# Separate leads for attention, scan and stores on the feed-forward blocks, and the sequence state summed by VectorE in SBUF

### What does this kernel compute?

```python
scale = np.minimum(mag, 0.999) / (mag + 1e-06)          # mag = |a|
a_re_n, a_im_n = (a_re * scale, a_im * scale)
for t in range(S):
    S_re, S_im = (ar * S_re - ai * S_im + kv, ar * S_im + ai * S_re)   # kv = outer(k_t, v_t)
    y[:, :, t] = np.einsum('bhd,bhde->bhe', q[:, :, t], S_re)
x = y.transpose(0, 2, 1, 3).reshape(B * S, H * D)       # 3072 x 384
h = x @ w_in                                            # 384 -> 2048
g = np.where(h >= 1, h, np.where(h <= -1, 0, (h + 1) ** 2 / 4))
x = g @ w_out                                           # 2048 -> 384
xn = x / rms(x) * rms_g
out = (silu(xn @ w_gate) * (xn @ w_val)) @ w_out2       # 384 -> 1536 -> 384
```

### What does the change do?

All plans become lists of pieces that carry their own lead: a piece with lead 1 works for the next step's tokens, 2 or 3 for the steps behind it. TensorE gets a plan of its own; the last chunk's y goes from slot 12 to the head of slot 13. VectorE scales the first chunk's q and k in slot 12 instead of 14 of the step before their use, the second chunk's in slot 15 of that step instead of slot 1 of the next, and the third's in slot 2 instead of 4; the first blocks of a scan begin one step before the rest of it. The update of the state no longer adds the old state on TensorE with a matmul with the identity: the new part alone is made in PSUM, and VectorE adds it to the state in SBUF (before, ScalarE copied the sum out). The steps begin at -4, the prologue's own work on the first half is in the plans, and the splitting and loading of the weights is spread anew over the steps ahead of the first.

```diff
 SP_PLAN = {
-    0: [("store", 1), ("q", 2)],
-    2: [("v", 1)],
-    3: [("qT", 1), ("kT", 1)],
-    4: [("store", 2), ("q", -3)],
-    6: [("y", 0)],
-    7: [("v", 2), ("kT", 2)],
-    9: [("y", 1)],
-    10: [("qT", 2)],
-    11: [("k", -3), ("y", 2), ("store", -3), ("qT", -3)],
-    14: [("kT", -3), ("v", -3)],
-    15: [("q", -2)],
+    0: [("store", 2, 1)],
+    1: [("v", 2, 1)],
+    3: [("kT", 2, 1)],
+    5: [("q", 0, 2), ("y", 0, 1), ("y", 1, 1)],
+    6: [("qT", 2, 1)],
+    7: [("y", 2, 1), ("q", 1, 2)],
+    9: [("store", 0, 2)],
+    11: [("kT", 0, 2)],
+    12: [("qT", 0, 2)],
+    13: [("store", 1, 2), ("q", 2, 2), ("v", 1, 2)],
+    14: [("v", 0, 2)],
+    15: [("kT", 1, 2), ("k", 3), ("qT", 1, 2)],
 }
 
-
-KT_AT = (1, 5, 9)
+PE_PLAN = [
+    ["d0", "d12", "up"],
+    ["d0", "d12", ("kt", 0, 1), "up", ("a", 0, 0, 1), ("a", 0, 1, 1)],
+    ["d0", "d12", "up"],
+    [("y", 0, 1), ("st", 0, 1), "d0", "d12", "up"],
+    ["d0", "d12", ("kt", 1, 1), "up", ("a", 1, 0, 1)],
+    [("a", 1, 1, 1), "d0", "d12", "up"],
+    ["d0", "d12", "up", ("y", 1, 1), ("st", 1, 1)],
+    ["d0", "d12", "up"],
+    ["d0", "d12", "up"],
+    ["d0", "d12", ("kt", 2, 1), "up"],
+    ["d0", "d12", "up", ("a", 2, 0, 1)],
+    ["d0", "d12", ("a", 2, 1, 1), "up"],
+    ["d0", "d12", "up"],
+    [("y", 2, 1), "d0", ("st", 2, 1), "d12", "up"],
+    ["d0", "d12", "up"],
+    ["d0", "d12", "up"],
+]
 
 DVE_PLAN = [
-    ["lo", ("carry",), ("block", 1), "g"],
-    [("block", 2), "lo", ("qk", 1), ("block", 3), "g"],
-    [("mask", 0, 0), ("block", 4), "lo", ("mask", 0, 1), ("block", 5), ("block", 6), "g"],
+    ["lo", "g", ("block", 4, 2), ("mask", 0, 0, 1), ("mask", 0, 1, 1)],
     ["lo", "g"],
-    ["lo", ("block", 7), ("block", 8), ("qk", 2), "g", ("block", 9)],
-    [("block", 10), ("block", 11), "lo", ("block", 12), "g"],
-    ["lo", ("mask", 1, 0), ("block", 13), "g", ("mask", 1, 1), ("block", 14), ("block", 15), ("totals",)],
-    ["lo", ("level", 0), "g", ("level", 1), ("xlo", 0)],
-    ["lo", ("level", 2), ("level", 3), ("level", 4), "g", ("power_in",), ("apply", 0)],
-    ["lo", ("mask", 2, 0), "g"],
-    [("apply", 1), "lo", ("mask", 2, 1), "g"],
-    [("apply", 2), "lo", "g"],
-    [("scale", 0), "lo", ("power",), "g", ("scale", 1)],
-    ["lo", ("scale", 2), ("xlo", 1), ("invert", 0), "g", ("invert", 1)],
-    [("kk",), "lo", "g", ("qk", 0)],
-    ["lo", ("xlo", 2), ("normalise",), "g"],
+    [("block", 5, 2), ("qk", 2, 1), "lo", "g", ("block", 6, 2), ("state", 0, 1), ("block", 7, 2)],
+    [("block", 8, 2), "lo", ("block", 9, 2), "g", ("block", 10, 2), ("block", 11, 2), ("block", 12, 2)],
+    ["lo", ("block", 13, 2), "g", ("block", 14, 2), ("power_in", 3), ("block", 15, 2), ("mask", 1, 0, 1),
+     ("totals", 2), ("mask", 1, 1, 1)],
+    ["lo", "g", ("level", 0, 2), ("level", 1, 2)],
+    ["lo", ("level", 2, 2), "g"],
+    [("level", 3, 2), "lo", ("level", 4, 2), ("apply", 0, 2), "g", ("state", 1, 1)],
+    ["lo", ("xlo", 0, 1), "g", ("apply", 1, 2)],
+    ["lo", "g"],
+    [("apply", 2, 2), "lo", ("scale", 0, 3), ("mask", 2, 0, 1), "g", ("mask", 2, 1, 1), ("power", 2), ("xlo", 1,
+     1)],
+    ["lo", ("scale", 1, 3), ("invert", 0, 2), "g"],
+    [("invert", 1, 2), "lo", ("kk", 2), "g", ("qk", 0, 2)],
+    ["lo", "g", ("scale", 2, 3)],
+    ["lo", "g", ("state", 2, 1), ("xlo", 2, 1), ("normalise", 3)],
+    ["lo", ("qk", 1, 2), "g", ("carry", 3), ("block", 1, 3), ("block", 2, 3), ("block", 3, 3)],
 ]
 
 ACT_PLAN = [
-    [("nim",), "hi", "up"],
-    ["hi", ("kt", 0), "up"],
     ["hi", "up"],
     ["hi", "up"],
-    [("y", 0), "hi", "up"],
-    [("state", 0), ("kt", 1), ("a_load",), "hi", "up"],
-    ["hi", ("xhi", 0), "up"],
+    ["hi", ("y1", -1), "up"],
+    [("y", 0, 1), "hi", ("a_load", 3), "up", ("kt", 1, 1)],
     ["hi", "up"],
-    [("squares",), "hi", ("y", 1), "up", ("state", 1), ("kt", 2)],
-    [("root",), "hi", "up"],
-    [("xhi", 1), "hi", ("inverse",), "up"],
-    ["hi", "up", ("pow01",)],
-    ["hi", ("pow2",), "up"],
-    [("y", 2), "hi", ("pow_inverse",), "up"],
-    ["hi", "up", ("state", 2), ("xhi", 2)],
+    [("squares", 3), "hi", "up"],
+    [("root", 3), "hi", "up"],
+    [("xhi", 0, 1), ("y", 1, 1), "hi", ("inverse", 3), "up"],
     ["hi", "up"],
+    ["hi", ("kt", 2, 1), "up"],
+    ["hi", ("xhi", 1, 1), "up", ("pow", 0, 2, 2)],
+    [("pow", 2, 3, 2), "hi", ("pow_inverse", 2), "up"],
+    [("y", 2, 1), "hi", "up"],
+    ["hi", "up"],
+    ["hi", "up"],
+    [("xhi", 2, 1), "hi", "up", ("nim", 3), ("kt", 0, 2)],
 ]
...
-        def act_state(act, n):
-            if n % SEQ_CH == SEQ_CH - 1:
-                return
-            act.wait_ge(st_done, kt_count(n) + 1)
-            act.wait_ge(y_done, n + 1)
-            nc.scalar.activation(state[:, :], turn[1][0:D2, 0:E], ACT.Copy).then_inc(s_copied, 1)
...
+        def dve_state(dve, n):
+            if n % SEQ_CH == SEQ_CH - 1:
+                return
+            dve.wait_ge(st_done, kt_count(n) + 1)
+            if n % SEQ_CH == 0:
+                wait(dve, y_done, n)
+                nc.vector.tensor_copy(state[:, :], turn[1][0:D2, 0:E]).then_inc(s_copied, 1)
+            else:
+                dve.wait_ge(y_done, n + 1)
+                wait(dve, s_copied, kt_count(n))
+                nc.vector.tensor_tensor(state[:, :], state[:, :], turn[1][0:D2, 0:E], ALU.add).then_inc(s_copied, 1)
...
-            first = n % SEQ_CH == 0
             pe.wait_ge(kt_copied, 2 * kt_count(n) + 2)
             pe.wait_ge(at_done, 2 * n + 2)
             pe.wait_ge(v_loaded[n % 2], 16 * (n // 2 + 1))
-            if not first:
-                pe.wait_ge(s_copied, kt_count(n))
-                nc.tensor.matmul(turn[1][0:D2, 0:E], ident[0:D2, 0:D2], state[:, :], start=True, stop=False,
-                                 skip_group_check=True)
             for head in range(H):
                 last = nc.tensor.matmul(turn[1][0:D2, head * D:(head + 1) * D], ktok[:, head, :],
                                         v[:, n % 2, head * D:(head + 1) * D],
-                                        start=(first and head == 0), stop=(head == H - 1), skip_group_check=True)
+                                        start=True, stop=True)
             last.then_inc(st_done, 1)
...
         def pe_up(pe, s, i):
             t = s * NF1 + i
+            if t == 0:
+                pe.wait_ge(w_cut, n_w)
...
-        def pe_step(pe, moe, att, scan):
-            for i in range(NF1):
-                t = None if moe is None else moe * NF1 + i
-                if t is not None and t >= LAG:
-                    pe_down(pe, t - LAG, (0,))
-                pe_att(pe, att, scan, i, False)
-                if t is not None:
-                    if t >= LAG:
-                        pe_down(pe, t - LAG, (1, 2))
-                    pe_up(pe, moe, i)
-                pe_att(pe, att, scan, i, True)
-                if moe is not None and att is None:
+        def pe_step(pe, s):
+            for i, plan in enumerate(PE_PLAN):
+                t = s * NF1 + i
+                for piece in plan:
+                    if piece in ("d0", "d12"):
+                        if t >= LAG:
+                            pe_down(pe, t - LAG, (0,) if piece == "d0" else (1, 2))
+                    elif piece == "up":
+                        if s >= 0:
+                            pe_up(pe, s, i)
+                    else:
+                        what, c, *rest, ahead = piece
+                        half = some(s + ahead)
+                        if half is not None:
+                            {"kt": pe_kt, "a": pe_a, "y": pe_y, "st": pe_st}[what](pe, chunk(half, c), *rest)
...
+FIRST = -4
+
+
+UP_CUT = 1
...
-HI_CUTS = {0: {3: (3, 5), 6: (5, 7), 9: (7, 8)},
-           1: {0: (8, 10), 2: (10, 11), 4: (11, 13), 7: (13, 15), 9: (15, 16)}}
-LO_CUTS = {0: {2: (1, 3), 5: (3, 5), 9: (5, 7)},
-           1: {0: (7, 9), 2: (9, 10), 4: (10, 12), 6: (12, 13), 8: (13, 15), 10: (15, 16)}}
-LATE_LOADS = {0: {10: (8, 10)}, 1: {1: (10, 11), 3: (11, 13), 6: (13, 15), 8: (15, 16)}}
+HI_CUTS = {-3: {7: (0, 2), 12: (2, 3), 13: (3, 4)},
+           -2: {2: (4, 5), 4: (5, 6), 6: (6, 7), 7: (7, 8), 10: (8, 9), 11: (9, 10), 14: (10, 11)},
+           -1: {1: (11, 12), 6: (12, 13), 7: (13, 14), 8: (14, 16)}}
+LO_CUTS = {-3: {10: (0, 1), 14: (1, 2)},
+           -2: {0: (2, 3), 3: (3, 4), 4: (4, 5), 5: (5, 6), 7: (6, 7), 8: (7, 8), 10: (8, 9), 11: (9, 10), 12: (10, 11)},
+           -1: {4: (11, 13), 8: (13, 14), 10: (14, 15), 12: (15, 16)}}
+LATE_LOADS = {-3: {10: (8, 10)},
+              -2: {0: (10, 11), 3: (11, 13)},
+              -1: {2: (13, 15), 3: (15, 16)}}
```

More of the change, by code:

```diff
@@ L345, in chunk, with some @@
             return NCH * h + c
+        def some(h):
+            return h if 0 <= h < STEPS else None
         def local(t, c):
@@ L392, in sp_k, with sp_step @@
             sp.dma_start(kk[:, :], kP[h]).then_inc(k_loaded, 16)
-        def sp_step(sp, att, scan, late=None):
+        def sp_step(sp, s, late):
```

(129 more changed lines are left out.)

### What does the profiler show before the change?

One profiled execution on the slowest core, in us unless ns is written; L12 is line 12 of the kernel. 1 busy time (PEld: TensorE's weight loads), 2 busy tenths in 40 slices (PEclk: granted clock), 3 DMA queues, 4 the chain that ended last, 5 costly groups with the idle time before them and its releaser, 6 DMA issues.

```text
span 1202.8 us, 15016 instructions
## 1 busy us (share of the span) xinstructions
PE 1035.5 (86%) x5864; PEld 923.9 (77%) x5864; DVE 681.0 (57%) x1187; ACT 527.2 (44%) x836; POOL 35.0 (3%) x34
## 2 busy tenths in 40 slices
PE   0035599798997998979989999999999999999996
PEld 0035499787987997879989998888888888888885
DVE  4987779678687796786753465342422424224221
ACT  4515347466475474654544575322323223232211
POOL 0000000000000000000000001500000000000000
PEclk9999699999999999999989999999999999999998
DMA  4255341542524415424143152201010010000000
GB/s 157 79 173 188 113 141 56 158 145 79 177 61 126 150 54 161 142 79 144 61 132 112 57 161 86 66 1 54 1 52 0 0 52 0 27 1 1 27 1 28
DMA packets 76472, 99.24 MB, mean 83 GB/s; under 512 B 4722, under 2 KB 60018, under 8 KB 75378
## 3 DMA queue, kind: packets, MB, share of 16 engines
q1 hardware_dynamic: 69266, 81.80, 22.5%
q10 hardware_dynamic: 7136, 16.52, 4.0%
HBM read 65.28 MB, written 33.03 MB: 82 GB/s over the span
## 4 chain that ended last, share of the span: by engine, by line
PE 64%; DMA 14%; DVE 12%; ACT 4%; issue 3%; ACTq 1%; SPq 1%; POOL 0%; DVEq 0%
PE s_val L1308 12%; PE s_gate L1308 12%; PE s_acc L1289 12%; PE f_acc L288 10%; PE f_up L279 10%; DMA f_kT<-kd 4%; PE f_turn L798 3%; DMA f_xf<-yd 3%; DMA f_qT<-qd 2%; DMA kd<-f_kpk 2%; PE f_turn L816 1%; PE f_turn L782 1%; DMA f_big<-aP 1%; DVE f_prd L562 1%; DMA yd<-f_y 1%
## 5 line engine op out<-in xcount | busy, mean ns | idle before, releaser
L1266 DVE TENSOR_TENSOR s_silu<-s_silu,s_val 128x512 f32<-128x512 f32 x72 | 49.5, 688 | 234.3 <-PE s_val L1308 234.3
L279 PE MATMUL f_up<-f_x_hi,f_wi_hi 128*128 128x384 f32 x384 | 132.6, 345 | 16.9 <-DVE f_x_lo L704 16.9
L288 PE MATMUL f_acc<-f_g_hi,f_wo_hi 128*128 128x384 f32 x384 | 141.8, 369 | 5.9 <-DVE f_g_lo L714 5.9
L288 PE MATMUL f_acc<-f_g_hi,f_wo_lo 128*128 128x384 f32 x384 | 132.1, 344 | 0.0
L288 PE MATMUL f_acc<-f_g_lo,f_wo_hi 128*128 128x384 f32 x384 | 131.9, 343 | 0.0
L279 PE MATMUL f_up<-f_x_lo,f_wi_hi 128*128 128x384 f32 x384 | 131.2, 342 | 0.0
L279 PE MATMUL f_up<-f_x_hi,f_wi_lo 128*128 128x384 f32 x384 | 130.9, 341 | 0.0
L782 PE MATMUL f_turn<-f_ident,f_kT 96*128 96x96 f32 x160 | 24.2, 310 | 113.9 <-DMA f_kT<-kd 108.4
L709 DVE SCALAR_TENSOR_TENSOR f_ramp<-f_ramp,f_up 128x384 f32<-128x384 f32 x128 | 70.4, 550 | 84.4 <-ACT f_ramp L492 84.4
L489 ACT ACTIVATE f_ramp<-f_up,f_consts 128x384 f32<-128x384 f32 x128 | 73.6, 575 | 97.6 <-PE f_up L279 94.7
L1249 ACT ACTIVATE s_g_hi<-s_silu 128x512 fp32r<-128x512 f32 x72 | 45.5, 633 | 158.8 <-DVE s_silu L1266 158.8
(11 more groups left out here) (122 smaller groups left out, 2191.5 us busy)
## 6 DMA issues: line engine op xcount, KB each, us to landing
qd<-f_qpk SPq DMA_DIRECT2D x24, 384.0 KB, 2.8
kd<-f_kpk SPq DMA_DIRECT2D x24, 384.0 KB, 3.6
f_qT<-qd SPq DMA_DIRECT2D x24, 384.0 KB, 3.7
f_kT<-kd SPq DMA_DIRECT2D x24, 384.0 KB, 4.5
f_big<-aP ACTq DMA_DIRECT2D x6, 1152.0 KB, 7.5
f_kk<-kP SPq DMA_DIRECT2D x8, 576.0 KB, 5.3
f_qraw<-qP SPq DMA_DIRECT2D x24, 192.0 KB, 4.5
f_v<-vP SPq DMA_DIRECT2D x24, 192.0 KB, 4.4
```

Of the source, the lines that this page charges most:

```text
L279: last = nc.tensor.matmul(dst, w[:, i, k, :], xs[:, k, :], start=(k == 0 and w is wi[0] and xs is x[0]), stop=(k == KT - 1 and w is wi[1]))
L288: last = nc.tensor.matmul(acc[k][:, :], w[:, i, k * P:(k + 1) * P], g[:, t % LAG, :], start=(i == 0 and w is wo[0] and g is g_hi), stop=(i ...
L1266: nc.vector.tensor_tensor(silu[:, i % LAG, :], silu[:, i % LAG, :], ps_val[i % 2][:, :], ALU.mult)\
```

### What were the times without the change?

| | |
|---|---|
| median of three runs | 1203.99 us |
| the profiled execution's own time, and its span | 1204.43 us, 1202.8 us |
| TensorE busy | 1035.5 us (86%), mean clock 0.975 |
| VectorE, ScalarE busy | 681.0 us (57%), 527.2 us (44%) |
| 0 to 150 us: busy TensorE, VectorE, ScalarE | 44.8, 114.4, 62.4 us |
| 300 to 360 us | 57.4, 44.3, 33.5 us, clock 0.96 |
| 480 to 540 us | 50.7, 49.7, 35.9 us, clock 0.97 |
| 760 to 1202 us | 432.8, 135.4, 121.4 us, clock 0.99 |
| 27 down matmuls in a row near 740 us | 4.82 us, so a slot's 18 take 3.2 us |
| mean of one: copy of y, x_hi, normalise | 0.59, 0.51, 2.55 us |

### What happened to the run time?

The edit saved 5.9% of the run time.

Four runs after the change had a median of 1133.38 us (1132.22 to 1134.46), against 1204.55 us for four runs before it: a ratio of 0.9411, 95% interval 0.9386 to 0.9435, or 71 us less. The profiled execution has a span of 1132.9 us.

The account below looks back on a forecast made before the run. TensorE was taken to bound the kernel: 31 us less on kT and qT, 6 less work, 9 more on x_lo and g_lo, 4 more in the run-up, about 6 back from clock: 1204 - 30 = 1174 us, 8 in 10 between 1150 and 1202.

Parts of the forecast that it names:

- fuller clock: In the feed-forward steps, where the clock stood at 0.97: about 6 us back.
- The end of a step: Last chunk's y moved to slot 13: x_lo wait from 7.2 to about 14 us, g_lo from 5.9 to 8.
- the xf transfer: Between the last chunk's y and the next step's first block: 8 us of the 11.8 us way to x_lo.
- The state: In the eight steps, 28 matmuls with the identity go, 0.485 us each, about half hidden by pipelining: about 6 us.
- The run-up: Before the first feed-forward block: VectorE does one more qk and three more scan blocks, about 4 us more.
- The other side: Transfers pile up in SyncE's queue behind slot 13, 6 us a step and longer run-up: about 1222 us; slower 0.09.
- kT and qT: TensorE's waits around each step's start: kT from 34.2 to about 5 us, qT 6.6 to about 3; 31 less.

### Why the direction was right and the size was not

The forecast was 1174 us, 30 us less, range 1150 to 1202; measured were 1133 us, 71 less.

- **The main cause.** In the kernel before, TensorE waited 4.1 to 5.0 us near the start of each step for the first chunk's keys, which go from VectorE to DRAM and back, and then ran at half clock. With the load of these keys no longer waiting for that round trip (they were read from the unscaled input), the old kernel fell from 1202.4 to 1155.1 us, 47 of the 71 us. With only this load moved back behind the next chunk's store, the new kernel rose from 1133.4 to 1204.1 us; its waits, 5.5 to 9.0 us, were then longer than the old ones. The forecast named this wait and had its length nearly right (34 us down to 5; measured 34.2 to 1.3, and for the queries 6.6 to 3, measured 3.3). Its sum took 31 us for the two, where its own figures give 33 and the traces 36.
- **The clock, a mis-sized term.** The forecast took back "about 6 us from fuller clock", from the mean of 0.97. Taking the wait away saved 14.8 us of busy time for the same matmuls, and unread matmuls put into the wait (the old kernel then took 1181.6 us) saved 12.4, their own time left out. The step's mean hid a stretch at 0.50, with matmuls 0.32 us apart instead of 0.17, behind every such wait: 2 us a step, on top of a wait of 4.5. The Trainium skill describes this pattern in "TensorE: Matmul & The Clock Gate", section "HAM oscillation — how this bites in real kernels": a wait for a DMA in every round lets the clock fall, and each round starts slow. The trace agrees (0.50 behind the wait, 1.00 with unread matmuls in the wait).
- **The end of a step, the step that failed outright.** The forecast had the last chunk's y, moved from slot 12 to the head of slot 13, come too late for the next step by way of DRAM (xf) and the split into x_hi and x_lo: TensorE's waits for x_lo (the low part of the next step's input) from 7.2 to 14 us, those for g_lo (the low part of the activation) from 5.9 to 8. Measured: none between steps for x_lo, and 5.3 for g_lo. The 8 us put down for the xf transfer was that of a first chunk, read off the chain of work that ended last. It was issued behind a load of 1152 KB and a store and a load of SyncE, all 0.7 to 1.1 us ahead of it. The last chunk's took 2.4 to 2.5 us in every step. All xf transfers of the kernel before, from issue to landing:

```profile
DMA to landing us min/median/max: 2.3/2.6/8.2
```

  With the median, 2.6, in place of 8, the way from the copied y to x_lo is 0.6 + 2.1 + 2.6 + 0.5 + 0.55 = 6.4 us, well inside the 10.5 that the forecast gave TensorE for its blocks until then. What had held x_lo up before was VectorE's order: x_hi came at 447.72 us, while x_lo waited until 451.78 behind two g_lo, a g and four products of the scaled q and k. These now stand behind it or in other slots:

```profile
447.72 0.51 ACT L483 ACTIVATE f_x_hi<-f_xf 128x384 fp32r<-128x384 f32 x1
...
449.43 1.02 DVE L686 TENSOR_TENSOR f_qpk<-f_big,f_qraw 128x384 f32<-128x384 f32 x2
...
450.37 1.02 DVE L691 TENSOR_TENSOR f_kpk<-f_big,f_kk 128x384 f32<-128x384 f32 x2
...
451.78 0.55 DVE L704 TENSOR_TENSOR f_x_lo<-f_xf,f_x_hi 128x384 fp32r<-128x384 f32 x1
```

  So the term was +9 and came out near -8.
- **The state.** Six us forecast; with the sum put back on TensorE the new kernel took 6.3 us more (1133.4 to 1139.7). The size was right, as far as runs of two rounds can tell.
- **The run-up.** Four us more forecast, for work done ahead of the first block; measured 1.4 less in two profiles, within a spread of 2.7 us that this point showed between two executions with the same work ahead of it. No gain or loss can be read from it.
- **The other side.** The forecast's case for a slower kernel had transfers pile up in SyncE's single queue, slow xf and stall VectorE at the scaled q and k. In the steps SyncE did wait longer for the stores of k ahead of their loads (7.4 us before, 36.5 after), but xf's median went only from 2.6 to 2.7 us, and VectorE's waits for the q load went from 7.6 us to none. The run with one transfer moved back (1133.4 to 1204.1 us) shows how near a slower kernel lay: one load's place in the queue was worth 71 us.

Set against the forecast, x_lo and g_lo make 17 of the missing 41 us, the clock 9, the run-up 5, kT and qT 5. The remaining 5 lie in busy time: in the steps it fell by 25.9 us, 11 more than the clock's 14.8, where the forecast had 6 for the matmuls with the identity. The profile puts 11.3 us of busy time to them; putting them back added 10.3, of which 3.0 was made up by shorter idle time. The waits for the mask gave nothing (2.4 us before, 3.1 after). That the last 15 us between the old kernel without the wait (1155.1), less 6.3 for the state, and the new one (1133.4) come from the new order of VectorE and ScalarE, is argued from the waits in the two traces and not shown by a run.

### What carries over to other kernels?

Price a wait of TensorE with the matmuls that follow it, not by the mean clock of the step: look at the spacing of the next matmuls. Here a wait of 4.5 us cost 6.6 (4.5 and 14.8 / 7). For a round trip through DRAM, compare the issue of its first transfer with the time of need: here the store was issued five us sooner, and its load had to stay ahead of the next chunk's store in SyncE's queue; behind it, as much was lost as the whole change had gained. When a transfer's time goes into a sum, take that of the same transfer in the same place, and look at minimum, median and maximum before taking one from a chain, which picks the long ones.

### What did the runs show of the hardware that was not expected?

The cost in clock hardly grew with the wait: 14.8 us of busy time for the seven waits of 4.1 to 5.0 us for the first chunk's keys in the kernel before, 16.1 for seven of 5.5 to 9.0 when their load was made late in the kernel after. Two shorter waits were followed by the lower clock too. In the kernel before, one of 2.30 us for the queries (qT) ended at 505.36 us; this stretch at the lower clock is gone in the run without the wait for the keys, so it is part of the 14.8. After the change one of 2.06 us, for the mask, ended at 371.6 us. The stretches, first before, then after:

```profile
505.36:511.36 6.00, 6.00 (x32) 6.00 (x32) 4.78 (x7) 4.42 (x8) 0.00 (x0) 0.72 0.01 2
...
366.00:372.00 6.00, 3.94 (x27) 3.62 (x27) 3.82 (x8) 5.94 (x6) 0.00 (x0) 1.00 0.54 152
372.00:378.00 6.00, 6.00 (x54) 5.64 (x51) 4.90 (x19) 5.08 (x9) 0.00 (x0) 0.72 0.13 36
```

Matmuls whose result nobody reads, put into a wait that could not be avoided, made the kernel before 21 us faster (1202.4 to 1181.6), though the keys came as late in the step as ever (7.0 us behind its first up block, 7.1 without them).
